# Attention and a two-part MLP on one core: the products with v taken for three query tiles at a time, and two weight blocks fewer split during attention

## The diff under test

The product with v is formed for three tiles at once, in twelve products of 384 columns, twice a head, where it was formed for two tiles in twelve products of 256 columns three times a head. Its parts stand at new places: in the body p = 0 four products ahead of the transposes and four behind them, in p = 1 eight ahead of the transposes, in p = 2 eight behind them, with the bit sums (moved here from p = 1) in their middle. ScalarE copies the product out at the head of the bodies p = 0 and p = 1. Five in place of seven weight blocks are split during attention (NEARLY), the others during the first MLP chunk, four steps ahead in place of five (LEAD). At the start GpSimd takes over three small operations for the bit sums and VectorE one copy. GpSimd scales and splits x in one body and splits v after it.

```diff
@@ sizes
-GROUPS = QT // 2
+PAIRS = QT // 2
+
+WIDE = 3
+WIDES = QT // WIDE
+UNITS = 2 * QT
...
-LEAD = 5
-NEARLY = NPAIR - 1
+LEAD = 4
+NEARLY = NPAIR - 3
...
-            pt_hi = sb(att, "pt_hi", [P, 2, QT, 2, P], F32R)
-            pt_lo = sb(att, "pt_lo", [P, 2, QT, 2, P], F32R)
+            pt_hi = sb(att, "pt_hi", [P, WIDES, QT, WIDE, P], F32R)
+            pt_lo = sb(att, "pt_lo", [P, WIDES, QT, WIDE, P], F32R)
...
-            po = po_bank[:, 0:2 * P]
+            po = po_bank[:, 0:WIDE * P]
...
@@ gpsimd, start
+                scaled = bits[:, 0:2 * BITROWS].rearrange("p (a n) -> p a n", a=2)
+                pool.wait_ge(c_sign, 4)
+                pool.wait_ge(c_proj, 16)
+                nc.gpsimd.tensor_scalar(scaled, proj_raw[:], factor[1], 1.0, ALU.mult, ALU.mult).then_inc(c_both, 1)
+                pool.wait_ge(c_phi, 1)
+                nc.gpsimd.tensor_copy(p_both[:, :, 0:BITROWS], p_up_halves[:, :, 0:BITROWS]).then_inc(c_both, 1)
+                pool.wait_ge(c_both, 2)
+                nc.gpsimd.tensor_tensor(p_both[:, :, DH:DH + BITROWS], scaled, p_up_halves[:, :, 0:BITROWS],
+                                        ALU.subtract).then_inc(c_both, 1)
+                pool.wait_ge(c_both, 3)
+
                 pool.wait_ge(s_hi0, 1)
                 pool.wait_ge(s_hi, 1)
                 nc.gpsimd.tensor_copy(k_hm[0:DH, 0], qk_hi[DH:P, 0]).then_inc(s_first, 1)
-                pool.wait_ge(s_lo0, 1)
-                nc.gpsimd.tensor_copy(q_lm[0:DH, 0, 0:HALF], qk_lo[0:DH, 0, 0:HALF]).then_inc(s_first, 1)
-                pool.wait_ge(s_first, 2)
+                pool.wait_ge(s_first, 1)
...
@@ gpsimd, attention body
                         split_qk(i + 2, h, t + 1)
-                        split_v(i + 1, 1 - h, t + h)
                         if h == 0:
                             early_split(t - 1)
                         else:
+                            scale_x(t - 1)
                             split_x(t - 1)
+                        split_v(i + 1, 1 - h, t + h)
                         add_pv(i - 1, 1 - h)
-                        if h == 0:
-                            scale_x(t - 1)
...
@@ scalar
-                def pv_out(g, i, h, k):
-
-                    if not exists(g, NQ // 2):
-                        return
-                    act.wait_ge(s_pv, g + 1)
-                    if k == 0:
+                def pv_out(i, h, g):
+
+                    if not exists(i, NHEAD):
+                        return
+                    act.wait_ge(s_pv, WIDES * i + g + 1)
+                    if g == 0:
                         upto(s_add, act, i - 1)
-                    nc.scalar.activation(pv_sb[:, h, 2 * P * k:2 * P * (k + 1)], po[:, :],
+                    nc.scalar.activation(pv_sb[:, h, WIDE * P * g:WIDE * P * (g + 1)], po[:, :],
                                          ACT.Copy).then_inc(s_pe, 1)
...
@@ scalar, attention body
-                        for p in range(GROUPS):
+                        for p in range(PAIRS):
                             i, jj = 2 * t + h, QT * h + 2 * p
                             first = isinstance(i, int) and i == 0
-                            upto(s_pv, act, pair_of(t, jj) - 1)
+                            if p < WIDES:
+                                pv_out(i - 1, 1 - h, p)
                             probs_hi(t, jj, 0)
                             exp(t, jj + 2)
                             probs_hi(t, jj, 1)
                             probs_hi(t, jj, 2)
-                            if p == 1:
+                            if p == 2:
                                 lower_sums(i + 2)
                             exp(t, jj + 3)
-                            pv_out(pair_of(t, jj) - 1, i if p else i - 1, h if p else 1 - h, (p - 1) % GROUPS)
                 attention_loop(act, body)
+                pv_out(NHEAD - 1, 1, 0)
...
@@ vector, start
+                dve.wait_ge(s_lo0, 1)
+                nc.vector.tensor_copy(q_lm[0:DH, 0, 0:HALF], qk_lo[0:DH, 0, 0:HALF]).then_inc(s_mk0, 1)
                 dve.wait_ge(c_rows, 1)
                 dve.wait_ge(c_first, 16)
+                dve.wait_ge(c_both, 3)
                 first_bit(0)
                 for half in range(2):
                     query_marks(0, half)
-                nc.vector.scalar_tensor_tensor(out=p_both[:, :, DH:DH + BITROWS], in0=proj_raw[:], scalar=factor[1],
-                                               in1=p_up_halves[:, :, 0:BITROWS], op0=ALU.mult,
-                                               op1=ALU.subtract).then_inc(c_both, 1)
-                nc.vector.tensor_copy(p_both[:, :, 0:BITROWS], p_up_halves[:, :, 0:BITROWS]).then_inc(c_both, 1)
                 row_max(0, 0)
                 row_max(1, 1)
                 row_max(2, 0)
...
@@ vector, attention body
                                 row_max(n + 3, jj + 3)
+                            if first and p == 1:
+                                query_marks(1, 0)
                             if p == 2:
                                 row_sums(i, h)
                             probs_lo(t, jj, 1)
                             probs_lo(t, jj, 2)
-                            if p == 1:
+                            if first and p == 1:
+                                query_marks(1, 1)
+                            if p == 2:
                                 bit(i + 2)
                             row_max(n + 4, jj + 4)
-                            if start:
-                                for half in range(2):
-                                    query_marks(1, half)
                             if p == 2:
                                 mark(i + 2)
                                 invert_sums(i, h)
...
@@ tensor, products with v
-                def pv(t, jj, half):
-
-                    if jj < 0:
-                        t, jj = t - 1, jj + 2 * QT
-                    g, i, s, gg = pair_of(t, jj), 2 * t + jj // QT, jj // QT, (jj // 2) % 2
-                    if not exists(g, NQ // 2):
-                        return
-                    if half == 0:
-                        upto(s_pe, pe, g)
-                        if isinstance(g, int) and g == 0:
+                def pv(i, h, g, begin, end):
+
+                    if not exists(i, NHEAD):
+                        return
+                    if begin == 0:
+                        upto(s_pe, pe, WIDES * i + g)
+                        if isinstance(i, int) and (i, g) == (0, 0):
                             pe.wait_ge(s_bit, 2)
+
                         for k in range(3):
-                            pe.wait_ge(s_pl[k], g + 1)
+                            pe.wait_ge(s_pl[k], PAIRS * i + (PAIRS if g else 1 if k == 2 else 2))
                         pe.wait_ge(s_vl, i + 1)
-                    for kt in range(3 * half, 3 * half + 3):
-                        w = v_hl[:, s, kt].rearrange("p a d -> p (a d)")
-                        for part_ in (pt_hi, pt_lo):
-                            first = kt == 0 and part_ is pt_hi
-                            fin = kt == QT - 1 and part_ is pt_lo
-                            last = nc.tensor.matmul(po[:, :], w,
-                                                    part_[:, gg, kt].rearrange("p c q -> p (c q)"),
-                                                    start=first, stop=fin)
-                    if half == 1:
+                    for unit in range(begin, end):
+                        kt, part_ = unit // 2, (pt_hi, pt_lo)[unit % 2]
+                        last = nc.tensor.matmul(po[:, :], v_hl[:, h, kt].rearrange("p a d -> p (a d)"),
+                                                part_[:, g, kt].rearrange("p c q -> p (c q)"),
+                                                start=(unit == 0), stop=(unit == UNITS - 1))
+                    if end == UNITS:
                         last.then_inc(s_pv, 1)
...
@@ tensor, attention body
-                        for p in range(GROUPS):
+                        for p in range(PAIRS):
                             i, jj = 2 * t + h, QT * h + 2 * p
                             n = 2 * QT * t + jj
-                            ahead = p == GROUPS - 1
-                            start = isinstance(i, int) and i == 0 and p == 0
+                            ahead = p == PAIRS - 1
+                            start = isinstance(i, int) and (i, p) == (0, 0)
                             for odd in range(2):
                                 scores(n + 2 + odd, i + ahead, (h + ahead) % 2, t + (h + ahead) // 2,
                                        (jj + 2 + odd) % (2 * QT))
                                 if start and odd == 0:
                                     transposes(0, 0, 0, (0,))
                             if start:
+                                transposes(0, 0, 0, (1,))
                                 first_bit_sums(1)
-                                transposes(0, 0, 0, (1,))
                                 continue
```

(76 more changed lines are left out.)

## What the kernel has to compute

```python
# q, k, v: (2, 8, 768, 64) float32; proj: (64, 6)
q_bits = einsum('bhsd,dk->bhsk', q, proj) > 0          # k_bits in the same way
mask   = bucket(q_bits)[..., :, None] == bucket(k_bits)[..., None, :]
scores = where(mask, scale * q @ k^T, -1e9)
attn   = softmax(scores)
x      = (attn @ v), heads side by side -> (1536, 512)
h      = x @ w_in                                      # 512 -> 2048
x      = (h * tanh(softplus(h))) @ w_out               # 2048 -> 512
h      = x @ w2_in                                     # 512 -> 1024
out    = layernorm(h * softmax(h)) * g_ln @ w2_out     # 1024 -> 512
```

## Where the time went without the edit

| what | value |
|---|---|
| time, median of three runs | 623.71 us (623.25 to 623.73) |
| the profiled execution's own time | 624.14 us |
| its span | 622.0 us |
| TensorE (PE) busy | 613.0 us, 99% |
| VectorE (DVE) busy | 453.2 us, 73% |
| ScalarE (ACT) busy | 393.9 us, 63% |
| GpSimd (POOL) busy | 206.5 us, 33% |
| granted TensorE clock | full in all 40 slices |

### Its profile

The page is one execution under the profiler, slowest core; times in us unless marked ns, Lnnn a source line. Parts: engine busy times, 40 slices in busy tenths (PEclk is TensorE's granted clock), DMA queues, the critical chain, the costliest instruction groups (busy, mean ns, idle before and its releaser), DMA issues.

```text
span 622.0 us, 10322 instructions
## 1 busy us (share of the span) xinstructions
PE 613.0 (99%) x3361; PEld 536.6 (86%) x3361; DVE 453.2 (73%) x850; ACT 393.9 (63%) x730; POOL 206.5 (33%) x187
## 2 busy tenths in 40 slices
PE   8899989999999999999999999999999999999997
PEld 6899989999999987888888888888888888888886
DVE  7989989999989968975565555676666676756562
ACT  7789879889898957654454444565555355445452
POOL 8559678898877710000000000000000132323330
PEclk9999999999999999999999999999999999999999
DMA  7677888867776222320000000011210023231421
GB/s 193 164 182 169 210 201 196 194 175 182 198 201 160 56 76 68 109 79 18 0 1 0 1 1 2 18 51 51 52 52 18 1 67 103 60 94 51 84 69 52
DMA packets 48548, 56.83 MB, mean 91 GB/s; under 512 B 29896, under 2 KB 33152, under 8 KB 48512
## 3 DMA queue, kind: packets, MB, share of 16 engines
q1 hardware_dynamic: 48224, 56.32, 35.6%
q10 hardware_dynamic: 288, 0.06, 0.1%
HBM read 25.29 MB, written 3.19 MB: 46 GB/s over the span
## 4 chain that ended last, share of the span: by engine, by line
PE 95%; DVE 2%; issue 1%; ACT 1%; POOL 1%; DVEq 0%; POOLq 0%; ACTq 0%
PE out L1449 11%; PE h L393 10%; PE pv_out L1034 10%; PE scores L976 10%; PE probs_t L1008 9%; PE acc L1256 7%; PE acc L1257 7%; PE acc L1258 7%; PE h L374 7%; PE h L375 7%; PE h L376 7%; PE probs_t L946 1%; PE probs_t L947 1%; PE probs_t L1044 1%; DVE q_lm L830 0%
## 5 line engine op out<-in xcount | busy, mean ns | idle before, releaser
L856 DVE TENSOR_TENSOR pt_lo<-probs_t,pt_hi 128x512 fp32r<-128x512 f32 x144 | 94.2, 681 | 18.6 <-ACT pt_hi L728 18.4
L1301 POOL TENSOR_TENSOR st<-st 128x1 f32<-128x1 f32 x12 | 10.0, 832 | 283.2 <-DVE st L1396 283.2
L1133 ACT ACTIVATE u_sb<-h 128x512 f32<-128x512 f32 x48 | 28.7, 598 | 112.4 <-PE h L376 112.4
L728 ACT ACTIVATE pt_hi<-probs_t 128x512 fp32r<-128x512 f32 x144 | 80.1, 593 | 22.2 <-PE probs_t L1008 22.2
L708 ACT ACTIVATE probs<-held,nmax 128x768 f32<-128x768 f32 x96 | 90.1, 938 | 3.9 <-DVE held L850 3.5
L850 DVE TENSOR_SCALAR_CACHE_REDUCE held<-scores 128x768 f32<-128x768 f32 x96 | 90.7, 945 | 1.2 <-PE scores L976 1.2
L1034 PE MATMUL pv_out<-pt_hi,v_hl 128*128 128x256 f32 x288 | 75.4, 296 | 0.0
L1034 PE MATMUL pv_out<-pt_lo,v_hl 128*128 128x256 f32 x288 | 71.5, 282 | 0.0
L1008 PE MATMUL probs_t<-id_sb,probs 128*128 128x128 f32 x576 | 71.0, 273 | 0.0
L1211 DVE TENSOR_SCALAR u_sb<-u_sb 128x512 f32<-128x512 f32 x48 | 20.5, 427 | 66.5 <-ACT u_sb L1133 66.4
L1008 PEld LDWEIGHTS probs_t<-id_sb,probs 128*128 128x128 f32 x576 | 65.7, 141 | 2.2 <-ACT probs L708 0.4
(11 more groups left out here) (142 smaller groups left out, 1500.8 us busy)
## 6 DMA issues: line engine op xcount, KB each, us to landing
w_raw<-in_w SPq DMA_DIRECT2D x16, 512.0 KB, 4.4
qk_raw<-in_qk_t SPq DMA_DIRECT2D x15, 384.0 KB, 5.2
q_hh<-qk_hi SPq DMA_DIRECT2D x30, 192.0 KB, 4.7
w_raw<-in_w SPq DMA_DIRECT2D x16, 256.0 KB, 2.6
v_raw<-in_v SPq DMA_DIRECT2D x16, 192.0 KB, 3.7
moved<-pv_sb SPq DMA_DIRECT2D x16, 192.0 KB, 4.1
inv_all<-inv_rows SPq DMA_DIRECT2D x16, 192.0 KB, 4.4
out<-osb SPq DMA_DIRECT2D x12, 256.0 KB, 2.0
```

Of the source, the lines that this page charges most:

```text
L728: nc.scalar.activation(blocks(pt_hi, jj, g), bankful(g), ACT.Copy).then_inc(s_ph[g], 1)
L856: nc.vector.tensor_tensor(blocks(pt_lo, jj, g), bankful(g), blocks(pt_hi, jj, g), ALU.subtract).then_inc(s_pl[g], 1)
```

## On the chip

New time over old: 1.0405, so slower.

The changed kernel took 649.23 us (median of five runs, 647.86 to 650.45) against 623.73 us, a ratio of 1.0405 (95% interval 1.0391 to 1.0418): 25.5 us slower, where 13.3 us were forecast. Its page first: span, busy time, and the chain that ended last.

The account below looks back on a forecast made before the run. TensorE was taken to set the pace in attention; 623.7 us plus 12 for fifteen heads plus 2.4 for the first and last was given as about 637.5, with 637.0 us likeliest and 629.0 to 641.5 as the range.

Parts of the forecast that it names:

- Smaller products save 2.5 us: Attention on TensorE: 24 products of 4.2 us in place of 36 of 4.3 remove about 0.15 us a head, 2.5 in 16.
- The stall between the second and third transposes: Attention, p = 1 to p = 2: only eight score products stand between the transposes, so TensorE stalls about 0.9 us a head.
- the first of the two causes given: Second score block of p = 2, due after 2.0 us, overwrites a bank VectorE's reduction frees 2.8 us after the transposes began.
- the second cause given: The odd tile's exponential ends 3.95 us after the transposes of p = 1 and would hold odd transposes wanted at 3.3 us.
- TensorE has no other stall, so a head loses 0.8 us net: Attention: TensorE has no slack elsewhere; the stall net of smaller products costs 0.8 us a head, 12 us in fifteen heads.
- The first and last heads, 2.4 us in all: Attention's ends: the last head waits some 1.4 us without next scores; the first loses about 1 us by put-off products.
- The extra weight blocks in the MLP are nothing within a microsecond: MLP's first chunk: the extra blocks now split there were counted as nothing within a microsecond.
- The strongest way to the other side: Attention: VectorE and ScalarE run ahead to be ready at p = 2, giving 621.2 us; chance of faster by over 0.2%: 0.1.

## Looking back

### Why the prediction was right in direction and half in size

The forecast was 637.0 us, with 629.0 to 641.5 as its range; 649.23 us were measured. The likeliest direction was right, the size was not: 25.5 us of loss against 13.3.

**The main cause.** The change costs 25.5 us through two causes that overlap, and either of them is enough for most of it. The one that sets the time of the changed kernel was overlooked: GpSimd's new order makes a ring over the DMA queue. GpSimd now splits v as the last thing before it sums the halves of a product with v; in the queue a load that waits for this split stands ahead of the transfer that the sum waits for, so that once a head GpSimd waits for its own split, the queue and the transfer, and the marks that TensorE's next scores need stand behind the same load. That order alone, put into the old kernel, took it from 624.13 to 645.68 us, 21.6 us more, and in the changed kernel the chain of work that ended last holds nothing but GpSimd, the queue and this transfer from 40 to 158 us. The other cause is the one forecast: between the transposes of a head's second and third pair of tiles TensorE has only the next scores to do, 2.7 us with the transposes themselves, while it takes 2.8 us until VectorE has freed the scores' bank, and the second half of the scores after that, 3.7 us in all. With the ring taken away (the transfer of the product with v ahead of the load in the DMA queue, and the marks made by ScalarE) the kernel took 641.73 us: 18.2 us of the loss stay, and its heads take 14.4 us in place of 13.2. The two losses do not add up, since both stretch the same heads: the ring raises heads of 14.4 us to 15.3 from the seventh head on, 0.9 times 8, or 7.3 us, which agrees with the 7.5 us that the kernel without it wins. For the same reason no edit alone is a gain: with the transposes spaced more evenly and the ring left, the kernel took 649.07 us; with the transfer moved and the marks left to VectorE, where GpSimd holds them up, it took 650.43 us; more even transposes and the moved transfer together gave 638.45 us.

**Smaller products save 2.5 us.** That is, 24 products of 384 columns a head in place of 36 of 256. The prices were right (0.17 us and 0.12 us a product), but what a head saved was nearer to 0.1 us than 0.15: TensorE's work in a head, without its waits, adds up to 13.1 us in the changed kernel against 13.2 before. It is a trifle beside the rest. (The forecast's sum was also added up wrongly: 623.7 + 12 + 2.4 is 638.1 us, not 637.5, and the likeliest time was put at 637.0 without a reason.)

**The stall between the second and third transposes, 0.9 us a head.** Right in place and size, and in the first of the two causes given. The gap, 2.7 us of work, took 3.69 us, a loss of 1.0; the second half of the scores, forecast to be wanted 2.0 us after the transposes began, started 2.89 us after them, and its row says that it waited for VectorE's reduction. The odd tile's exponential, the second cause given, ended 3.96 us after them and held up nothing more, as the odd transposes came later by then anyway. In the old kernel with this spacing alone the same gap also took 3.69 us.

**TensorE has no other stall, so a head loses 0.8 us net.** This step failed: there is another stall. From the first to the second transposes TensorE's own work is 4.8 us; they take 5.10, for there too the odd tile's scores wait for VectorE's reduction, which stands behind a low part and so behind ScalarE's high part. A head lost 1.2 us net, and 13 such heads lose 16 us, not 10.

**The first and last heads, 2.4 us in all.** Too low by about 2 us. At the third head the transposes are 2.3 us late (42.34 in place of 40.05 us), where 1 us was forecast; TensorE waits 2.66 us there for the second head's query marks, which are now made in the body whose next scores need them. The last head adds 0.9 us (its wait of 1.4 us for VectorE came as forecast), and 1.4 us stand behind its transposes. With these, the loss adds up: 2.3 + 16 for the spacing + 7.3 for the ring + 0.9 + 1.4, less 2.3 us that the kernel before had itself lost in two heads by a wait of its own, make 25.6 us, where the span grew by 25.1.

**The extra weight blocks in the MLP are nothing within a microsecond.** Right: from the last transposes to the end 400.2 us against 398.8, of which the 24 products with v that stand there, now wider, explain 1.3.

**What the prediction did not name at all: GpSimd and the DMA queue.** This is the step whose failure cost most, 7.3 us of the 12.2 missed: their part was put at nothing without a reason. I took GpSimd's share of busy time, below that of the others, for slack. The change moved its split of v behind the weight split and just ahead of a sum; the load that follows this split stands in the queue ahead of the transfer that the sum needs. A head of GpSimd is then its work, 11.5 us ((30.5 - 7.6) / 2, two heads less their two waits), and one full round of queue and transfer, about 3.8 us. The work could have been added up from the trace of the kernel before, and the order read from the diff; their sum of 15.3 us, held against the 14 us forecast for TensorE, names what sets the pace.

**The strongest way to the other side** (VectorE and ScalarE run ahead, only the smaller products count, 621.2 us) did not happen: VectorE was idle 1.44 us ahead of the low part of each second pair, waiting for ScalarE's high parts of the very transposes in question, so it had no work to run ahead with.

### What to carry to other kernels

When products are moved to even out or enlarge work, write down the distance between the starts of what the other engines feed on (here the transposes), in each of the bodies, and hold the shortest against their whole chain: an average that fits says nothing. Then look for rings through in-order queues: for each engine whose order the diff changes, follow what its last operation releases, what stands behind that in the DMA queue, and whether the engine itself waits for it; its pace is its work plus one such round. And where removing one limit gains nothing, look for a second one at the same pace before the first is dismissed.

### What the runs showed of the hardware

A small VectorE operation from SBUF to SBUF can be held up by GpSimd. The mark (56 x 384) took 0.47 us at its shortest and 2.38 at its longest; one of 2.32 us began at 117.66 us, when GpSimd had just begun a product of 2.25 us, and ended 0.2 us after it. With the transfer moved in the DMA queue the mark took 1.9 us or more in nine of thirteen heads, and each of the nine ended 0.2 us after an operation of GpSimd. Given to ScalarE it took 0.71 us in all 13 heads (706 to 713 ns), and the kernel with the transfer moved fell from 650.43 to 641.73 us. VectorE's low parts, which read PSUM, kept their time: 682 ns on average with the transfer moved, 684 in the changed kernel and 681 before. The Trainium skill, in "SBUF — State Buffer", section "SBUF: two separate sides", says that VectorE and GpSimd share a pair of SBUF ports, which a VectorE operation needs in its two-port modes or with two inputs in SBUF (against a GpSimd operation that reads SBUF), that whichever of the two starts first holds the pair for a whole instruction, and that ScalarE never waits for it; the rows above agree with that, though they do not show in which mode the mark ran.

The wait goes by how the two engines happen to stand to each other in time: the same mark had a median of 0.63 us in the changed kernel and 2.13 us where only two entries of the DMA queue were swapped.

TensorE's granted clock fell when it was kept waiting: in the old kernel with GpSimd's new order it did nothing from about 105 to 106.9 us, and the clock was 0.50 from 107 to 110 us and full again at 111; a product of 256 columns took 0.21 us there in place of 0.12. In the changed kernel, whose waits are spread over more places, the profiled execution kept the full clock.
